# The second pair's similarities in the first head: between the transposes, or in blocks of three behind them

## The diff under test

In the first head the similarities no longer stand between the transposes. Query tile 1 is as before. At tiles 2, 3 and 4 the three similarities now follow all six transposes of that tile. No other head changes.

```diff
-                sims_by_transposes = ({2: (3, None), 3: (6, None), 4: (9, None)} if first else
-                                      {0: (None, 0), 1: (6, None), 2: (None, 9)}) if sim else {}
+                sims_by_transposes = {0: (None, 0), 1: (6, None), 2: (None, 9)} if sim and not first else {}
                 for qt in range(QT):
                     n = g * QT + qt
                     score(pp, g, n, slot, qt)
                     if before or qt >= 2:
                         transpose_probs(n - 2, qt % 2, pp=pp + 1, first_sim=sims_by_transposes.get(qt, (None, None)))
                     if first and (slot, qt) == (0, 1):
                         spin(2)
+                    if first and slot == 0 and 1 <= qt <= 4:
                         for t in range(3):
-                            similarity(pp + 1, t)
+                            similarity(pp + 1, 3 * (qt - 1) + t)
+                    if first and (slot, qt) == (0, 1):
                         spin(2)
...
                     if before and qt % GT == 0:
-                        probs_v(g - 1, 1 - slot, qt // GT, range(GT, QT), pp=pp + 1, first_sim=3 if sim and qt == 0 else None)
+                        probs_v(g - 1, 1 - slot, qt // GT, range(GT, QT), pp=pp + 1, first_sim=3 if sim and not first and qt == 0 else None)
```

## What the kernel has to compute

```
q_assign = np.argmax(np.einsum('bhsd,hcd->bhsc', q_n, c_n), axis=-1)   # 16 clusters
k_assign = np.argmax(np.einsum('bhsd,hcd->bhsc', k_n, c_n), axis=-1)
mask = q_assign[:, :, :, None] == k_assign[:, :, None, :]
scores = where(mask, scale * q @ k.T, -1e9)
attn = softmax(scores)
out = attn @ v          # 2 batches x 8 heads, 768 rows, head size 64
```

## Where the time went without the edit

| | |
|---|---|
| device time, median of 3 (lowest to highest) | 806.27 us (806.08 to 806.28) |
| the profiled execution, its own time | 806.3 us |
| its span in the profile | 804.5 us |
| TensorE busy, share of the span | 794.7 us, 99% |
| VectorE, ScalarE, GpSimd busy | 458.3, 361.4, 365.5 us |
| granted TensorE clock | 1.00 throughout |
| TensorE busy in 19.00 to 26.00 us | 2.17 of 2.40, 2.15 of 2.40, 1.96 of 2.20 us |
| TensorE busy in 43.00 to 60.00 us | 17.00 of 17.00 us |
| VectorE busy in 30.00 to 43.00 us | 12.08 of 13.00 us |
| similarities that stand side by side (from 16.66 to 16.88 us) | 0.22 us from one to the next |
| mixed with transposes, on the chain that ended last | 0.14 us each, the transposes too |
| score products at tile 6 to the transposes behind them (27.57 to 28.27 us) | 0.70 us |

### Its profile

The page is one execution under the profiler, slowest core; times in us unless marked ns, Lnnn a source line. Parts: engine busy times, 40 slices in busy tenths (PEclk is TensorE's granted clock), DMA queues, the critical chain, the costliest instruction groups (busy, mean ns, idle before and its releaser), DMA issues.

```text
span 804.5 us, 13176 instructions
## 1 busy us (share of the span) xinstructions
PE 794.7 (99%) x4412; PEld 674.7 (84%) x4413; DVE 458.3 (57%) x716; ACT 361.4 (45%) x740; POOL 365.5 (45%) x311
## 2 busy tenths in 40 slices
PE   8999999999999999999999999999999999999997
PEld 5899999999997788888888888888888888888886
DVE  5888988988997989999867004531212122121211
ACT  6878878878886344334343443111212111121112
POOL 6798898898891355455454634000411002010001
PEclk9999999999999999999999999999999999999999
DMA  7473363463342587778767304300101000010001
GB/s 200 116 193 96 109 182 95 116 174 95 87 116 74 175 243 216 254 245 255 226 204 227 107 37 108 115 0 14 31 9 53 1 14 13 1 53 0 1 1 52
DMA packets 48665, 86.62 MB, mean 108 GB/s; under 512 B 17856, under 2 KB 19904, under 8 KB 48624
## 3 DMA queue, kind: packets, MB, share of 16 engines
q1 hardware_dynamic: 41888, 69.36, 30.0%
q0 software_dynamic: 3856, 11.33, 4.8%
q10 hardware_dynamic: 2880, 5.39, 1.8%
HBM read 73.29 MB, written 11.30 MB: 105 GB/s over the span
## 4 chain that ended last, share of the span: by engine, by line
PE 78%; issue 16%; DVE 2%; POOL 1%; DMA 1%; ACT 1%; POOLq 0%; DVEq 0%
PE bank L1733 9%; PE bank L1663 9%; PE bank L1464 8%; PE bank L1632 7%; PE bank L1630 7%; PE bank L1631 7%; PE bank L1670 4%; PE bank L1737 4%; PE bank L1431 4%; PE bank L1480 4%; PE bank L1452 4%; PE bank L1482 3%; PE bank L1504 2%; PE bank L1677 2%; PE bank L1391 2%
## 5 line engine op out<-in xcount | busy, mean ns | idle before, releaser
L1355 DVE TENSOR_TENSOR ab_raw<-bank,a_sb 128x512 f32<-128x512 f32 x35 | 24.2, 691 | 183.8 <-PE bank L1632 183.8
L409 DVE CAST w_split<-stage 128x1024 fp32r<-128x1024 f32 x68 | 69.9, 1028 | 68.3 <-PE bank L1670 52.7
L1096 DVE TENSOR_TENSOR pT_lo<-bank,pT_hi 128x384 fp32r<-128x384 f32 x192 | 98.4, 548 | 9.6 <-ACT pT_hi L846 9.2
L846 ACT ACTIVATE pT_hi<-bank 128x384 fp32r<-128x384 f32 x192 | 85.3, 491 | 38.7 <-PE bank L1464 37.8
L1128 DVE TENSOR_REDUCE neg_max<-bank 128x1 f32<-128x768 f32 x96 | 91.3, 952 | 18.9 <-PE bank L1452 18.4
L413 DVE TENSOR_TENSOR w_split<-stage,w_split 128x1024 fp32r<-128x1024 f32 x72 | 99.3, 1382 | 2.4
L717 POOL TENSOR_TENSOR hT_lo<-hT_raw,hT_hi 128x512 fp32r<-128x512 f32 x38 | 54.8, 1444 | 77.8 <-ACT hT_raw L921 77.6
L866 ACT ACTIVATE probs<-bank,neg_max 128x768 f32<-128x768 f32 x96 | 87.0, 906 | 6.3 <-DVE neg_max L1128 5.4
L1464 PE MATMUL bank<-ident,probs 128*128 128x128 f32 x576 | 88.8, 276 | 0.6 <-DVE pT_lo L1096 0.6
L981 ACT ACTIVATE a_sb<-bank 128x512 f32<-128x512 f32 x35 | 20.9, 597 | 131.9 <-PE bank L1632 131.9
L1733 PE MATMUL bank<-w_split,hT_hi 128*128 (+1 forms) x304 | 79.5, 403 | 0.0
(11 more groups left out here) (269 smaller groups left out, 1763.2 us busy)
## 6 DMA issues: line engine op xcount, KB each, us to landing
stage<-w SPq DMA_DIRECT2D x64, 512.0 KB, 4.5
q_raw<-qT SPq DMA_DIRECT2D x32, 192.0 KB, 3.7
k_raw<-kT SPq DMA_DIRECT2D x32, 192.0 KB, 3.9
sorted_y<-y_sb ACTq DMA_DIRECT2D x19, 257.0 KB, 5.0
q_pair<-qT SPq DMA_DIRECT2D x8, 384.0 KB, 4.5
v_raw<-v_keys SPq DMA_DIRECT2D x16, 192.0 KB, 3.8
stage<-w_a SPq DMA_DIRECT2D x6, 512.0 KB, 4.4
stage<-w_b SPq DMA_DIRECT2D x6, 512.0 KB, 4.4
```

The costliest lines, as they stand in the source:

```text
L846: act.activation(pT_hi[:, half, part * GT:(part + 1) * GT, j * P:(j + 1) * P], pT_ps[part].rearrange("p (k q) -> p k q", q=P), ACT.Copy).t ...
L1096: dve.tensor_tensor(pT_lo[dst], pT_ps[part].rearrange("p (k q) -> p k q", q=P), pT_hi[dst].bitcast(F32), ALU.subtract).then_inc(s_pl, 1)
```

## Measured

Run time stayed within half a per cent, down by 0.13%.

The changed kernel takes 805.12 us (median of 20 runs, 804.92 to 805.47) against 806.16 us for the kernel before on the same chips (20 runs, 805.86 to 806.86). The ratio is 0.9987, with a 95% interval of 0.9981 to 0.9993: 1.0 us faster. The span of the profiled execution fell from 804.5 to 803.5 us.

The account below looks back on a forecast made before the run. The prediction took TensorE's own work, about 2.05 us a tile, as the limit after the change. Three tiles gaining about 0.3 us each, 0.9 us at most, became 0.8 us off: 805.5 us, range 804.9 to 806.3 us.

Parts of the forecast that it names:

- the loop without similarities: First head, tiles 2 to 4: first three transposes, ScalarE's copy, VectorE's subtraction, bank's return; claimed to fall to 1.81 us.
- TensorE's work became the limit: First head, about 18 to 26 us: with the loop shortened, TensorE's fuller period of about 2.05 us sets the pace.
- a tile at about 2.05 us: TensorE's work per tile after the change: transposes 0.67 us, similarities 0.66 us, two score products 0.70 to 0.80 us.
- The sum: Gain over the first head's three query tiles: 0.9 us at most, of which 0.8 us was taken off the kernel.
- three tiles gain 0.3 us each: Three query tiles of nine blocks in the first head, each shorter by about 0.3 us from 2.36 us.
- a wait of 0.24 us: TensorE's wait on the bank loop at the first unmixed tile of the first head, 0.24 us before the change.
- 1.33 us: TensorE's work in a changed tile: six transposes at 0.67 us plus three side-by-side similarities at 0.66 us.
- my 0.70 to 0.80 us: TensorE's two score products in each tile of the first head, claimed to take 0.70 to 0.80 us.
- The discount: Between 26 and 42 us VectorE is nearly full and may keep some gain; 0.8 us taken from 0.9 us at most.
- waits that stay: First head's three tiles: some of the gain of 0.9 us at most lies in TensorE waits that remain; no separate size.
- The next pair's load: Similarities finish earlier by time, though later in their tile, so cluster steps and the next pair's load lose nothing.

## Looking back

### Why the prediction was right

I had forecast 805.5 us, 0.8 us off. The changed kernel took 805.12 us against 806.16 us, 1.0 us off (ratio 0.9987, 0.9981 to 0.9993), inside the range of 804.9 to 806.3 us. The mechanism was right; that the size came so near is in part luck, as told below.

**The main cause is shown.** In the first head TensorE was held by a PSUM bank: three transposes fill it, ScalarE copies it, VectorE subtracts, and only then may TensorE write it again. The three similarities stood inside this loop, and taking them out is what gave the 1.0 us. The kernel before, from the timelines of TensorE and ScalarE, tiles 4 and 5:

```profile
23.41 0.38 PE L1391 MATMUL bank<-cen_pair,k_pair 128*128 128x32 f32 x2 [0.25 <-DVE pT_lo L1096]
...
24.54 0.87 ACT L846 ACTIVATE pT_hi<-bank 128x384 fp32r<-128x384 f32 x2 [0.61 <-PE bank L1464]
...
26.32 0.90 ACT L846 ACTIVATE pT_hi<-bank 128x384 fp32r<-128x384 f32 x2
```

With the similarities between the first three transposes, ScalarE could start its copy 1.13 us after the bank had come free (23.41 to 24.54 us). With three transposes alone it started after 0.55 us (25.77 to 26.32 us), and in the changed kernel after 0.53 us (20.86 to 21.39 us). The copy, VectorE's subtraction and the way back add 1.23 us (24.54 to 25.77 us), so a tile took 2.36 us; without the similarities the loop is about 1.78 us. With one, two and three similarities put into the loop a tile took 2.00, 2.18 and 2.36 us, with none 2.03 us. A block of three ahead of all the transposes took 805.40 us when it stood ahead of TensorE's wait for the bank and 806.40 us when it stood behind it, with the same order of matmuls.

I had taken the loop without similarities for 1.81 us, the distance between two of VectorE's subtractions. VectorE had no recorded wait between these two, so that was its own work and not the bank's loop. The two lie so near each other that it did no harm.

**TensorE's work became the limit, as forecast.** I had put a tile at about 2.05 us after the change, and it took 2.03 us. Two repeated similarities, added to see whether TensorE has room, lengthened the time from tile 2's scores to the first product with V by 0.44 us in the changed kernel (7.48 to 7.92 us) and by nothing in the kernel before (8.48 us).

**The sum was near, but its parts lay elsewhere.** I had said that three tiles gain 0.3 us each. Tile 2 lost 0.14 us, because the dearer block stands there and nothing had waited; the next two gained 0.32 and 0.33 us; tile 5, which has no similarities and which I had counted only as a wait of 0.24 us, gained 0.49 us: its transposes start 0.40 us sooner behind its scores, and all six take 0.58 us instead of 0.67 us. Together that's 1.00 us, of which the three tiles that I counted gave half. The terms were off too: six transposes and three similarities cost 1.24 us as blocks (18.83 to 20.07 us) and not 1.33 us, since the first similarity behind a transpose still costs 0.14 us. The two score products took 0.79 us (20.07 to 20.86 us), near the top of my 0.70 to 0.80 us, while my 2.05 us leaves only 0.72 us for them. The two misses nearly cancel.

**The discount was mis-sized.** I had taken off part of the gain for waits that stay and for VectorE between 26 and 42 us. From the first product with V (26.44 us before) to the same point at the end of the second head (41.50 us) the kernel took 15.06 us before and 15.07 us after. TensorE's wait of 0.31 us in it moved along unchanged, and the full 1.0 us reached the end. VectorE is nearly full there, but its chain begins with the scores that TensorE makes for tile 6, and these came earlier too (27.57 to 26.63 us).

**The next pair's load.** I had said that the similarities are finished earlier and the load of the next pair loses nothing. The last group starts at 23.55 us instead of 23.41 us, but its last similarity at 23.92 us where it was 24.05 us; the load was issued at 25.36 us where it was 25.11 us, behind other loads in the same queue. It cost nothing: the next pair's first head makes its first similarity from this load at 42.73 us, where it was 43.66 us, and no wait is recorded for it.

**What I had not seen** is that the second part's bank has the same loop, by the rows of one run. With the similarities mixed into the second part's transposes, the kernel took 805.94 us and a tile 2.30 us, where I expected 804.6 to 805.2 us. Mixing itself isn't the cost: in the later pairs, where TensorE is full, taking the similarities out of the transposes made the kernel 2.7 us slower (807.80 us), 0.15 us a group.

### What to carry to other kernels

Where an engine waits for a buffer to come back, work put between the wait and the buffer's last write lengthens the loop, even if the engine has time to spare; put it ahead of the wait or behind the write, and count every buffer that goes round. Where the same engine is full, only the cost of the instructions counts, and small matmuls mixed among transposes were cheaper here than side by side, by 0.15 us a group of three. So the same filler wants different places in the two stages; here the version with the lowest median kept the similarities apart and outside both waits, with two of them moved to tile 1: 804.78 us, beside 805.03 us for the changed kernel.

### What the runs showed of the hardware

A similarity cost 0.14 us behind a transpose and 0.22 us behind another similarity. The profile records a similarity as two matmuls with a weight load each (its 128x128 rows are the stationary side), and the loads as 192 ns, against 141 ns for a transpose. These durations don't give the spacings: side by side a similarity's two matmuls take 0.22 us together. Why mixing is cheaper stays open, as no run varied the load alone. The six small products that follow a block in a later pair cost 0.08 us more there too (0.67 us from 46.96 to 47.63 us, against 0.59 us from 47.95 to 48.54 us behind transposes). The Trainium skill's page "TensorE: Matmul & The Clock Gate", section "Back-to-back issue gap", says that in a stream of loads and matmuls the spacing is set by both. The rows agree as far as this goes: the same 32 columns cost 0.14 or 0.22 us by what stands ahead of them, so the columns alone don't set it. What part the load has, no run here shows.

The recorded wait understates the room. TensorE's waits on the first loop were 0.23 and 0.25 us, yet more was free, as a matmul's recorded end lies behind the point where the next can start (in the changed kernel a pair recorded from 20.51 us for 0.52 us is followed at 20.86 us, 0.17 us before its recorded end). In the kernel before, the scores' last pair of matmuls at tile 4 starts at 22.66 us and the next work at 23.41 us, 0.75 us later; in the changed kernel it's 0.35 us (20.51 to 20.86 us). So 0.40 us a tile was free, and one more similarity, which took 0.22 us of it, vanished in it with no wait left on record.
